# Covering 6016 tokens with blocks of 502 and 500 instead of twelve overlapping blocks of 502

## The chip, the cores and the metric

One core of a Trainium2 chip runs the whole kernel. The metric is the device time of one execution in microseconds (us), and the figure compared is the median over runs. TensorE is called PE below, VectorE DVE, ScalarE ACT, GpSimd POOL, SyncE SP. L338 is line 338 of the kernel.

## The reference, cut to what matters

Two batches of 6016 tokens with 256 channels go through attention over channels and then two gated layers:

```python
qn = q / (norm(q, axis=1) + 1e-6); kn = k / (norm(k, axis=1) + 1e-6)
s = kn.transpose(0, 2, 1) @ qn / tau          # 256 x 256 scores for each batch
a = softmax(s)
x = (v @ a).reshape(12032, 256)
h = x @ w_in                                  # 256 -> 2048
x = (h - tanh(h)) @ w_out                     # 2048 -> 256
gate = sigmoid(x @ w_gate)                    # 256 -> 1536
out = (gate * (x @ w_val)) @ w2_out           # 1536 -> 256
```

Every token is treated alike by the two layers. Tokens are therefore cut into blocks freely, and only their total counts.

## The kernel before, in words

Tokens lie along the free dimension of every tile, channels along the 128 partitions. A batch of 6016 tokens is cut into `PER_BATCH = 12` blocks of `N = 502` tokens (L32, L33). Twelve such blocks hold 6024 tokens, so the last block of a batch starts `OVERLAP = 8` tokens early (`token0`, L322 to L324): those eight tokens are computed twice, and the second result is not stored (`skip`, L371).

Two neighbouring blocks form a pair, `t = 0` and `t = 1`; there are `PAIRS = 6` pairs in a batch, numbered `i` from 0. For each batch, phase A (first layer, with the attention matrix multiplied into `w_in` beforehand) runs over the six pairs, and then phase B (second layer). Phase A writes its result to a DRAM tensor `x2_kept` of rows `N` long, and phase B reads it back. The order is batch 0 A, batch 0 B, batch 1 A, batch 1 B.

Within a pair the hidden features are worked through in quads: 8 quads in a pair of phase A, 12 in a pair of phase B. A quad does the input product of the pair with a scheme of seven products in place of eight (`m1` to `m7`), each of which calls `wide` (L599), and the output products through `narrow` (L644): four calls with two halves each in phase A, two calls with two halves each in phase B. Both call `products` (L334), which writes one product as three matmuls on L338, because every fp32 operand is kept as a high part (HI) and a low part (LO), and the terms HI·HI, LO·HI, HI·LO are summed. A quad of phase A is thus 21 + 24 = 45 matmuls, a quad of phase B 21 + 12 = 33. Each matmul has its own weight load, and each streams one row of 502 columns from `xp` (inputs) or `gp` (hidden values). Rows lie 502 x 4 = 2008 bytes apart in SBUF. Only the low-part terms read LO rows, which start 2008 bytes behind their HI rows.

Results go to PSUM: `ring` (four banks of 512) for the input products, `acc` for the output sums. `m1` starts a bank. ACT copies it to a second bank as a seed (`seed`, L850), and later products accumulate on both. ACT applies the functions and makes the high parts, DVE makes sums, differences and low parts, POOL prepares weights, and SP issues every DMA in program order: it loads the pair's `raw` tiles one pair ahead (`load_raw`, L352) and stores the evacuated `out_sb` (`store`, L365). The order of all instructions is written out by hand for each engine, with semaphores between them.

During most of batch 0's phase A, scores of batch 1 are computed between quads (`group1`). At the start, the scores of batch 0 (`group0`, L518) and the product of attention and `w_in` (`piece`, L583) come first.

Of the kernel before, what the change touches and what calls it, by code (L numbers as in the profile page):

```python
# [17 lines left out]
def attention_moe_kernel(nc, q, k, v_t, tau, w_in, w_out, w_gate, w_val, w2_out, out_t):  # L18
# [8 lines left out]
    BATCHES, SEQ, C = q.shape  # L27
    D_FF, D_FF2 = w_in.shape[1], w_gate.shape[1]
    CK = C // P
    FH = D_FF // P  # L30
    FP = D_FF2 // P
    PER_BATCH = 12  # L32
    N = (SEQ // PER_BATCH + 3) // 4 * 4 - 2  # L33
    BLOCKS = BATCHES * PER_BATCH
    OVERLAP = PER_BATCH * N - SEQ
    PAIRS = PER_BATCH // 2
    T = SEQ // P
    G = 3
    GROUPS = 16
    G1 = 2  # L40
    GROUPS1 = 24
    QUADS = {"A": FH // 2, "B": FP}
    assert CK == 2 and 0 <= OVERLAP < N <= 512 and N % 2 == 0
    assert T == G * (GROUPS - 1) + 2 == G1 * (GROUPS1 - 1) + 1
    assert FH == 16 and FP == 12 and BATCHES == 2
    HI, LO = 0, 1
# [3 lines left out]
    quads = []  # L50
# [8 lines left out]
    TOTAL = len(quads)  # L59
# [8 lines left out]
    v_v = v_t.rearrange("(k p) n -> p k n", p=P)  # L68
# [4 lines left out]
    out_v = out_t.rearrange("(k p) n -> p k n", p=P)  # L73
    x2_kept = nc.dram_tensor("x2_kept", (P, BLOCKS, CK, N), F32).ap()

    ctx = ExitStack()
    with ctx:
# [25 lines left out]
        xp = at("xp", [P, 11, 2, N], F32R, XP)  # L103
        raw = at("raw", [P, 2, CK, N], F32, RAW)
        stmp = at("stmp", [P, 2, N], F32, STMP)
        work = at("work", [P, 6, N], F32, WORK)
        gp = at("gp", [P, 4, 2, N], F32R, GP)
        out_sb = at("out_sb", [P, 2, CK, N], F32, OUT)
# [31 lines left out]
        acc = ctx.enter_context(nc.psum_tensor("acc", [P, 2, CK, 512], F32))  # L140
# [11 lines left out]
        raw_loaded = sem("raw_loaded")  # L152
        tau_loaded = sem("tau_loaded")
        stored = [sem(f"stored{t}") for t in range(2)]
# [163 lines left out]
        def place_x(g, c):  # L318

            return c + 7 if c < 4 and g % 2 else c  # L320

        def token0(block):  # L322
            b, n = divmod(block, PER_BATCH)
            return b * SEQ + n * N - (OVERLAP if n == PER_BATCH - 1 else 0)  # L324

        def layer(g):

# [6 lines left out]
        def products(out, w, x, first, last):  # L334

            terms = [(c, a, d) for c in range(len(w)) for a, d in ((HI, HI), (LO, HI), (HI, LO))]
            for n, (c, a, d) in enumerate(terms):
                ins = nc.tensor.matmul(out, w[c][a], x[c][d], start=first and n == 0,  # L338
                                       stop=last and n == len(terms) - 1, skip_group_check=True)
            return ins  # L340
# [4 lines left out]
        @block.sync  # L345
        def _(sp):
            def load_qk0(first, count, s):
                for x in range(2):
                    sp.dma_start(qk_raw[:, s, x, 0:count, :], qk_v[0][x][:, bass.ds(first, count), :])\  # L349
                      .then_inc(qk_loaded[s], 16)  # L350

            def load_raw(g):  # L352
                b, ph, i = layer(g)
                if g > 0:
                    sp.wait_ge(x_lo_done, 7 * g)
                for t in range(2):
                    n = b * PER_BATCH + 2 * i + t
                    if ph == "A":
                        sp.dma_start(raw[:, t, :, :], v_v[:, :, bass.ds(token0(n), N)]).then_inc(raw_loaded, 16)
                    else:  # L360
                        sp.wait_ge(stored[t], 16 * (2 * PAIRS * b + i + 1))
                        sp.dma_start(raw[:, t, :, :], x2_kept[:, n, :, :]).then_inc(raw_loaded, 16)

            def store(g, t):
                b, ph, i = layer(g)  # L365
                n = b * PER_BATCH + 2 * i + t
                sp.wait_ge(evacuated[t], g + 1)
                if ph == "A":
                    sp.dma_start(x2_kept[:, n, :, :], out_sb[:, t, :, :]).then_inc(stored[t], 16)
                else:  # L370
                    skip = OVERLAP if n % PER_BATCH == PER_BATCH - 1 else 0  # L371
                    sp.dma_start(out_v[:, :, bass.ds(token0(n) + skip, N - skip)], out_sb[:, t, :, skip:N])\
                      .then_inc(stored[t], 16)

            def load_win0(n):
                sp.dma_start(win0[n][:, :, :], w_in_v[:, :, n * 2 * P:(n + 1) * 2 * P]).then_inc(win0_loaded[n], 16)

            def load_win1(n):
                if n >= 3:
                    sp.wait_ge(piece_done, 8 + n - 2)  # L380
                sp.dma_start(win1[n % 3][:, :, :], w_in_v[:, :, n * 2 * P:(n + 1) * 2 * P]).then_inc(win1_loaded[n % 3], 16)

            def load_gv(b, n):
                u = unit(b, "B", n)
                wait_unit(sp, u - 2)
                both = w7_raw[:, u % 2, 0:4, :].rearrange("p (k j) c -> p k j c", j=2)
                for x in range(2):
                    sp.dma_start(both[:, :, 1 - x, :], gv_v[x][:, :, n * P:(n + 1) * P]).then_inc(w7_loaded[u % 2], 16)

            def load_wo(b, ph, j):  # L390
                u = WO_FIRST[b, ph] + j
                if u >= 2:
                    sp.wait_ge(wo_lo_done, 2 * (u - 1))
                src = w_out_v if ph == "A" else w2_out_v
                sp.dma_start(wo_raw[:, u % 2, :, :], src[:, 2 * j:2 * j + 2, :]).then_inc(wo_loaded[u % 2], 16)

            def load_qk1(g):
                if g >= 2:
                    sp.wait_ge(qk1_sq_done, g - 1)
                    sp.wait_ge(s1_done, g - 1)  # L400
                for x in range(2):
                    sp.dma_start(qk1_raw[:, g % 2, x, 0:group_count(g), :],
                                 qk_v[1][x][:, G1 * g:G1 * g + group_count(g), :]).then_inc(qk1_loaded[g % 2], 16)

            for g in range(QK_SLOTS):
                load_qk0(*group_tiles(g), g)
            sp.dma_start(tau_sb[:, :], tau.to_broadcast([P, 1])).then_inc(tau_loaded, 16)
            for g in range(QK_SLOTS, GROUPS):
                sp.wait_ge(sq_done, g - QK_SLOTS + 1)
                sp.wait_ge(s_done, g - QK_SLOTS + 1)  # L410
                load_qk0(*group_tiles(g), g % QK_SLOTS)
            load_raw(0)
            for n in range(3):
                load_win0(n)
            load_wo(0, "A", 0)
            load_wo(0, "A", 1)
            for n in range(3, FH // 2):
                load_win0(n)
            load_qk1(0)
            load_qk1(1)  # L420

            for Q in quads:
                for n in wo_units_at(Q):
                    load_wo(*n)
                if Q.q == 0 and Q.g > 0:
                    store(Q.g - 1, 0)
                    if Q.ph == "A":
                        store(Q.g - 1, 1)
                if Q.q == 1 and Q.g > 0 and Q.ph == "B":
                    store(Q.g - 1, 1)  # L430
                if Q.q == 1 and Q.g + 1 < ALL_PAIRS:
                    load_raw(Q.g + 1)
                if Q.s + 1 < TOTAL:
                    for b, ph, n in units_at(quads[Q.s + 1]):
                        if ph == "B":
                            load_gv(b, n)
                if Q.b == 0 and Q.ph == "B" and Q.i == PAIRS - 1 and 2 <= Q.q < 10:
                    load_win1(Q.q - 2)
                g = group_at(quads[Q.s - 1]) if Q.s > 0 else None
                if g is not None and g + 2 < GROUPS1:  # L440
                    load_qk1(g + 2)
            for t in range(2):
                store(ALL_PAIRS - 1, t)
            for t in range(2):
                sp.wait_ge(stored[t], 16 * ALL_PAIRS)
# [69 lines left out]
        def _(pe):  # L515
# [82 lines left out]

            def wide(Q, part, c, out, first):  # L599

                if Q.q == 0:
                    pe.wait_ge(x_lo_done, 7 * Q.g + c + 1)
                w = w7[:, place7(Q.ph, Q.q), :, part, :]
                x = xp[:, place_x(Q.g, c), :, :]
                return products(out, [(w[:, HI], w[:, LO])], [(x[:, HI], x[:, LO])], first, True)

            def m1(Q):
                if Q.s == 0:
# [35 lines left out]
            def narrow(Q, t, f, g, halves, first, last):  # L644

                if Q.i == 0:
                    pe.wait_ge(wo_lo_done, 2 * WO_FIRST[Q.b, Q.ph] + f + 1)
                for n in halves:
                    if first and n == 0:
                        pe.wait_ge(evacuated[t], Q.g)  # L650
                    w = wo[:, place_wo(f), :, n * P:(n + 1) * P]
                    ins = products(acc[:, t, n, 0:N], [(w[:, HI], w[:, LO])], [(gp[:, g, HI], gp[:, g, LO])], first, last)
                return ins

            BOTH = range(CK)
# [693 lines left out]
```

## Time and profile before

| | |
|---|---|
| Median of three runs | 2215.8 us (2214.74 to 2218.2) |
| The profiled execution, its own time | 2221.07 us |
| Its span | 2218.0 us |
| PE busy | 2203.0 us, 99% |
| DVE, ACT, POOL busy | 64%, 59%, 14% |
| Mean granted clock of PE | 0.996 |
| Matmuls on L338 | 9072 |

The span is the profiled stretch of the core, and 3.07 us lie around it. Busy time of PE counts each matmul from its start to its modelled end, and matmuls overlap, so that the mean of one (392 ns) is not its pace. The pace is read from the starts in the chain of work that ended last: there a piece such as "2.06 PE ring L338 x9" says that nine matmuls took 2.06 us from the first start to the start of what follows.

### The profile page before, as it was taken

The page shows a single profiled execution, that of the slowest core. Times are in us where ns is not written, and L with a number is a line of the kernel's source. Part 1 is how long each engine was busy: PE and PEld are TensorE (multiplying, and loading weights), DVE is VectorE, ACT ScalarE, POOL GpSimd, SP SyncE. Part 2 cuts the span into 40 slices and gives each one's busy share as a digit, 9 for nine tenths or more (in the row PEclk, how much of TensorE's full clock was granted, in tenths as well). Part 3 has the DMA queues.
Part 4 walks back from the last instruction along what each step waited for, and adds up shares of the span by engine and source line. Part 5 has one row for each costly group of instructions (what it writes and reads, how often), then busy time and mean ns, then how long its engine had stood idle before and what let it go on. Part 6 is the DMA issues. An engine that isn't in the chain of part 4 may idle for free.

```text
span 2218.0 us, 27816 instructions
## 1 busy us (share of the span) xinstructions
PE 2203.0 (99%) x9653; PEld 1824.4 (82%) x9653; DVE 1422.3 (64%) x2143; ACT 1311.8 (59%) x2202; POOL 316.8 (14%) x471
## 2 busy tenths in 40 slices
PE   9999999999999999999999999999999999999999
PEld 7788888888888888888888888888888888888887
DVE  4676666666765655666656777767776565566654
ACT  4666666566665564555556656656666555555554
POOL 0441121211560000000044000000066000000000
PEclk9899999999999999999999999999999999999999
DMA  8101211111120010110111101101112001011000
GB/s 295 51 10 63 69 39 66 48 64 64 39 66 21 18 38 0 38 38 1 62 38 52 38 1 38 38 1 38 57 40 65 30 8 38 1 38 38 1 19 19
DMA packets 56795, 93.58 MB, mean 42 GB/s; under 512 B 4432, under 2 KB 40528, under 8 KB 56656
## 3 DMA queue, kind: packets, MB, share of 16 engines
q1 hardware_dynamic: 56656, 91.82, 12.5%
q8 instruction: 76, 1.25, 0.2%
q14 instruction: 63, 0.52, 0.1%
HBM read 67.14 MB, written 24.66 MB: 41 GB/s over the span
## 4 chain that ended last, share of the span: by engine, by line
PE 98%; DMA 1%; DVE 0%; ACT 0%; POOL 0%; issue 0%; SPq 0%; ACTq 0%; DVEq 0%
PE ring L338 51%; PE acc L338 41%; PE acc L518 2%; PE ring L518 2%; PE ring L583 1%; PE acc L542 0%; PE acc L583 0%; DMA raw<-x_kept 0%; DMA qk_raw<-k 0%; POOL w L478 0%; DVE work L1178 0%; ACT out_sb L955 0%; PE ring L551 0%; POOL wo L486 0%; SPq L349 0%
## 5 line engine op out<-in xcount | busy, mean ns | idle before, releaser
L338 PE MATMUL ring<-xp,w 128*128 128x502 f32 x5040 | 1299.2, 392 | 2.1 <-DVE work L1178 2.0
L338 PEld LDWEIGHTS ring<-xp,w 128*128 128x128 f32 x5040 | 950.8, 189 | 202.0 <-DVE work L1178 3.8
L338 PE MATMUL acc<-gp,wo 128*128 128x502 f32 x4032 | 1050.3, 390 | 0.7 <-DVE gp L1224 0.4
L338 PEld LDWEIGHTS acc<-gp,wo 128*128 128x128 f32 x4032 | 761.0, 189 | 160.8 <-DVE gp L1224 1.2
L1178 DVE TENSOR_TENSOR work<-ring,work 128x502 f32<-128x502 f32 x240 | 163.3, 681 | 263.0 <-PE ring L338 261.5
L933 ACT ACTIVATE gp<-work 128x502 fp32r<-128x502 f32 x144 | 90.1, 626 | 329.9 <-DVE work L1204 329.9
L1170 DVE TENSOR_TENSOR ring<-ring,work 128x502 f32<-128x502 f32 x240 | 165.3, 689 | 178.1 <-PE ring L338 174.2
L1224 DVE TENSOR_TENSOR gp<-work,gp 128x502 fp32r<-128x502 f32 x240 | 167.5, 698 | 102.4 <-ACT gp L933 92.1
L1229 DVE TENSOR_TENSOR gp<-work,gp 128x502 fp32r<-128x502 f32 x240 | 165.5, 689 | 103.5 <-ACT gp L941 103.5
L864 ACT ACTIVATE work<-ring 128x502 f32<-128x502 f32 x240 | 141.4, 589 | 120.0 <-PE ring L338 113.9
L858 ACT ACTIVATE ring<-ring 128x502 f32<-128x502 f32 x240 | 137.5, 573 | 21.9 <-PE ring L338 1.1
L893 ACT ACTIVATE work<-ring 128x502 f32<-128x502 f32 x144 | 85.1, 591 | 97.6 <-PE ring L338 96.2
L478 POOL TENSOR_TENSOR w<-w_raw,w 128x256 fp32r<-128x256 f32 (+1 forms) x156 | 104.8, 703 | 143.7 <-ACT w L800 143.7
L486 POOL TENSOR_TENSOR wo<-wo_raw,wo 128x256 fp32r<-128x256 f32 x56 | 47.5, 869 | 520.6 <-ACT wo L813 520.6
L495 POOL TENSOR_TENSOR sq_acc<-sq_acc,qk_sq 128x256 f32<-128x256 f32 x94 | 66.4, 738 | 306.9 <-ACT qk_sq L820 306.9
L1183 DVE TENSOR_TENSOR work<-ring,work 128x502 f32<-128x502 f32 x96 | 65.4, 681 | 65.3 <-ACT work L870 65.3
L1204 DVE TENSOR_TENSOR work<-ring,work 128x502 f32<-128x502 f32 x144 | 98.1, 681 | 11.9 <-ACT work L893 1.2
L870 ACT ACTIVATE work<-ring 128x502 f32<-128x502 f32 x96 | 56.6, 590 | 79.0 <-PE ring L338 79.0
L941 ACT ACTIVATE gp<-work 128x502 fp32r<-128x502 f32 x144 | 89.8, 624 | 21.9 <-DVE work L1210 8.3
L907 ACT ACTIVATE gp<-work 128x502 fp32r<-128x502 f32 x96 | 60.1, 627 | 71.8 <-DVE work L1183 71.0
L1210 DVE TENSOR_TENSOR work<-work 128x502 f32<-128x502 f32 x144 | 99.9, 694 | 0.0
L466 POOL TENSOR_TENSOR w_raw<-w_raw 128x128 f32<-128x128 f32 x39 | 25.6, 657 | 424.4 <-DMA w_raw<-w_val 414.3
(100 smaller groups left out, 1602.5 us busy)
## 6 DMA issues: line engine op xcount, KB each, us to landing
raw<-v_t SPq DMA_DIRECT2D x24, 502.0 KB, 5.1
x_kept<-out_sb SPq DMA_DIRECT2D x24, 502.0 KB, 3.0
raw<-x_kept SPq DMA_DIRECT2D x24, 502.0 KB, 5.0
out_t<-out_sb SPq DMA_DIRECT2D x22, 502.0 KB, 3.2
wo_raw<-w_out SPq DMA_DIRECT2D x28, 256.0 KB, 3.1
qk_raw<-q SPq DMA_DIRECT2D x24, 256.0 KB, 2.6
qk_raw<-k SPq DMA_DIRECT2D x24, 256.0 KB, 2.9
qk_raw<-q SPq DMA_DIRECT2D x15, 384.0 KB, 3.8
```

The source lines that it names most:

```text
L338: ins = nc.tensor.matmul(out, w[c][a], x[c][d], start=first and n == 0, stop=last and n == len(terms) - 1, skip_group_check=True)
L478: pool.tensor_tensor(w[:, LO, a:z, :], w7_raw[:, u % 2, 1 + a:1 + z, :], w[:, HI, a:z, :].bitcast(F32), ALU.subtract).then_inc(w7_lo_done, 1)
L858: A.activation(y, x, ACT.Copy).then_inc(seeded, 1)
L864: A.activation(work[:, W5, :], banks(Q.s)[1], ACT.Copy).then_inc(m5_kept, 1)
L933: A.activation(gp[:, 1 - Q.q % 2, HI, :], work[:, W12, :], ACT.Copy).then_inc(hi12_done, 1)
L941: A.activation(gp[:, 2 + Q.q % 2, HI, :], work[:, W22, :], ACT.Copy).then_inc(hi22_done, 1)
L1170: V.tensor_tensor(m5_bank, x, work[:, W5, :], ALU.add).then_inc(u4_made, 1)
L1178: V.tensor_tensor(work[:, WH, :], banks(Q.s)[0], work[:, W5, :], ALU.add).then_inc(c22_made, 1)
L1204: V.tensor_tensor(w, banks(Q.s)[1], w, ALU.mult).then_inc(tile12_made, 1)
L1210: V.tensor_tensor(w, work[:, WH, :], w, ALU.mult).then_inc(tile22_made, 1)
L1224: V.tensor_tensor(gp[:, g, LO, :], work[:, W12, :], gp[:, g, HI, :].bitcast(F32), ALU.subtract)\
L1229: V.tensor_tensor(gp[:, g, LO, :], work[:, W22, :], gp[:, g, HI, :].bitcast(F32), ALU.subtract)\
```

## The change

Blocks of two widths cover a batch exactly. `WIDE` counts the pairs whose blocks are 502 tokens: (6016 - 12 x 500) / 4 = 4. Pairs 0 to 3 keep 502, pairs 4 and 5 take 500, and 8 x 502 + 4 x 500 = 6016. The tiles, their rows of 2008 bytes and `x2_kept` stay as they were; the matmuls and DMAs of narrow pairs touch only the first 500 columns. ACT, DVE and POOL instructions are not touched: they go on working on 502 columns, of which two hold old values in narrow pairs. `m1` (part 0) of a quad takes the wider of its own width and the next quad's, because the bank that it starts is the one that the next quad seeds and accumulates on.

```diff
-    OVERLAP = PER_BATCH * N - SEQ
+    WIDE = (SEQ - PER_BATCH * (N - 2)) // 4
...
         def token0(block):
             b, n = divmod(block, PER_BATCH)
-            return b * SEQ + n * N - (OVERLAP if n == PER_BATCH - 1 else 0)
+            return b * SEQ + sum(width(x // 2) for x in range(n))
+        def width(i):
+            return N if i < WIDE else N - 2
...
                     if ph == "A":
-                        sp.dma_start(raw[:, t, :, :], v_v[:, :, bass.ds(token0(n), N)]).then_inc(raw_loaded, 16)
+                        sp.dma_start(raw[:, t, :, 0:w], v_v[:, :, bass.ds(token0(n), w)]).then_inc(raw_loaded, 16)
                     else:
                         sp.wait_ge(stored[t], 16 * (2 * PAIRS * b + i + 1))
-                        sp.dma_start(raw[:, t, :, :], x2_kept[:, n, :, :]).then_inc(raw_loaded, 16)
+                        sp.dma_start(raw[:, t, :, 0:w], x2_kept[:, n, :, 0:w]).then_inc(raw_loaded, 16)
...
                 if ph == "A":
-                    sp.dma_start(x2_kept[:, n, :, :], out_sb[:, t, :, :]).then_inc(stored[t], 16)
+                    sp.dma_start(x2_kept[:, n, :, 0:w], out_sb[:, t, :, 0:w]).then_inc(stored[t], 16)
                 else:
-                    skip = OVERLAP if n % PER_BATCH == PER_BATCH - 1 else 0
-                    sp.dma_start(out_v[:, :, bass.ds(token0(n) + skip, N - skip)], out_sb[:, t, :, skip:N])\
-                      .then_inc(stored[t], 16)
+                    sp.dma_start(out_v[:, :, bass.ds(token0(n), w)], out_sb[:, t, :, 0:w]).then_inc(stored[t], 16)
...
             def wide(Q, part, c, out, first):
+                cols = width(Q.i)
+                if part == 0 and Q.s + 1 < TOTAL:
+                    cols = max(cols, width(quads[Q.s + 1].i))
...
-                x = xp[:, place_x(Q.g, c), :, :]
-                return products(out, [(w[:, HI], w[:, LO])], [(x[:, HI], x[:, LO])], first, True)
+                x = xp[:, place_x(Q.g, c), :, 0:cols]
+                return products(out[:, 0:cols], [(w[:, HI], w[:, LO])], [(x[:, HI], x[:, LO])], first, True)
...
-                    ins = products(acc[:, t, n, 0:N], [(w[:, HI], w[:, LO])], [(gp[:, g, HI], gp[:, g, LO])], first, last)
+                    x = gp[:, g, :, 0:width(Q.i)]
+                    ins = products(acc[:, t, n, 0:width(Q.i)], [(w[:, HI], w[:, LO])], [(x[:, HI], x[:, LO])], first, last)
```

## Rows read from the trace of the kernel before

**Rows 1.** The page, busy us of each engine, share of the span, instructions
```profile
PE 2203.0 (99%) x9653; PEld 1824.4 (82%) x9653; DVE 1422.3 (64%) x2143; ACT 1311.8 (59%) x2202; POOL 316.8 (14%) x471
```

**Rows 2.** The page, chain of work that ended last, shares by engine
```profile
PE 98%; DMA 1%; DVE 0%; ACT 0%; POOL 0%; issue 0%; SPq 0%; ACTq 0%; DVEq 0%
```

**Rows 3.** The page, groups: busy us, mean ns, idle before and its releaser
```profile
L338 PE MATMUL ring<-xp,w 128*128 128x502 f32 x5040 | 1299.2, 392 | 2.1 <-DVE work L1178 2.0
L338 PE MATMUL acc<-gp,wo 128*128 128x502 f32 x4032 | 1050.3, 390 | 0.7 <-DVE gp L1224 0.4
```

**Rows 4.** Windows of two pairs: length, busy of PE, PEld, DVE, ACT, POOL; clock; DMA
```profile
1499.17:1581.47 82.30, 82.30 (x361) 68.00 (x360) 59.14 (x92) 52.03 (x90) 0.00 (x0) 1.00 0.07 26
2026.39:2116.73 90.34, 90.34 (x397) 74.80 (x396) 54.72 (x83) 48.13 (x81) 0.00 (x0) 1.00 0.07 24
```

**Rows 5.** Chain in order of time (start us, us, what), quads of phase A
```profile
1194.07 2.06 PE ring L338 x9
1204.35 2.06 PE ring L338 x9
1214.64 2.06 PE ring L338 x9
...
1395.73 0.70 PE ring L338 x3
```

**Rows 6.** Chain in order of time, four quads of a pair of phase B
```profile
2029.98 2.06 PE ring L338 x9
...
2037.53 2.06 PE ring L338 x9
...
2042.30 0.67 PE acc L338 x3
...
2045.04 2.06 PE ring L338 x9
...
2052.59 2.06 PE ring L338 x9
```

**Rows 7.** Chain in order of time, matmuls of one column and of 256 columns
```profile
552.19 1.68 PE ring L551 x16
...
13.89 23.31 PE acc L518 x108
```

**Rows 8.** Waits of PE: us in total, times, longest us
```profile
PE ring L338 <- DVE work L1178: 2.0, 3, 1.1
PE acc L338 <- DVE gp L1224: 0.4, 2, 0.2
```

**Rows 9.** Chain in order of time, first pair of batch 0's phase B
```profile
627.23 0.34 SPq L369
...
627.67 0.38 SPq L362
...
628.09 6.62 DMA raw<-x_kept
...
634.73 0.70 DVE stmp L1143
...
636.19 0.68 DVE work L1178
```

**Rows 10.** Stores, issue on SP, ns min/median/max, first and last start
```profile
L369 SPq DMA_DIRECT2D x_kept<-out_sb x24: 326/338/343, 167.2 to 1679.6; - x24
L372 SPq DMA_DIRECT2D out_t<-out_sb x24: 372/388/389, 711.5 to 2214.8; - x24
```

**Rows 11.** The page, DMA issues: count, KB each, median us from issue to landing
```profile
raw<-v_t SPq DMA_DIRECT2D x24, 502.0 KB, 5.1
x_kept<-out_sb SPq DMA_DIRECT2D x24, 502.0 KB, 3.0
raw<-x_kept SPq DMA_DIRECT2D x24, 502.0 KB, 5.0
out_t<-out_sb SPq DMA_DIRECT2D x22, 502.0 KB, 3.2
```

More of the change, by code:

```diff
@@ L42, in attention_moe_kernel @@
     QUADS = {"A": FH // 2, "B": FP}
-    assert CK == 2 and 0 <= OVERLAP < N <= 512 and N % 2 == 0
+    assert CK == 2 and 0 <= WIDE <= PAIRS and N <= 512 and N % 2 == 0
     assert T == G * (GROUPS - 1) + 2 == G1 * (GROUPS1 - 1) + 1
@@ L357, in load_raw @@
                     n = b * PER_BATCH + 2 * i + t
+                    w = width(i)
                     if ph == "A":
-                        sp.dma_start(raw[:, t, :, :], v_v[:, :, bass.ds(token0(n), N)]).then_inc(raw_loaded, 16)
+                        sp.dma_start(raw[:, t, :, 0:w], v_v[:, :, bass.ds(token0(n), w)]).then_inc(raw_loaded, 16)
                     else:
                         sp.wait_ge(stored[t], 16 * (2 * PAIRS * b + i + 1))
-                        sp.dma_start(raw[:, t, :, :], x2_kept[:, n, :, :]).then_inc(raw_loaded, 16)
+                        sp.dma_start(raw[:, t, :, 0:w], x2_kept[:, n, :, 0:w]).then_inc(raw_loaded, 16)
             def store(g, t):
@@ L367, in store @@
                 sp.wait_ge(evacuated[t], g + 1)
+                w = width(i)
                 if ph == "A":
-                    sp.dma_start(x2_kept[:, n, :, :], out_sb[:, t, :, :]).then_inc(stored[t], 16)
+                    sp.dma_start(x2_kept[:, n, :, 0:w], out_sb[:, t, :, 0:w]).then_inc(stored[t], 16)
                 else:
-                    skip = OVERLAP if n % PER_BATCH == PER_BATCH - 1 else 0
-                    sp.dma_start(out_v[:, :, bass.ds(token0(n) + skip, N - skip)], out_sb[:, t, :, skip:N])\
-                      .then_inc(stored[t], 16)
+                    sp.dma_start(out_v[:, :, bass.ds(token0(n), w)], out_sb[:, t, :, 0:w]).then_inc(stored[t], 16)
             def load_win0(n):
```

## The prediction

> **What bounds the kernel now.** I read the page's busy times first: PE is busy for 2203.0 of 2218.0 us, while DVE stands at 64% and ACT at 59% [rows 1]. The chain of work that ended last says the same: 98% of it is PE [rows 2], and nearly all of that is line 338, in two groups of 5040 and 4032 matmuls, before which PE was idle for 2.1 and 0.7 us [rows 3]. So the kernel is a row of 9072 matmuls back to back, and its time is their number times their pace. The mean of 392 ns in the groups is no pace, since matmuls overlap. The pace I take from windows over one pair each. A pair of phase A, with 8 x 45 = 360 matmuls, lasts 82.30 us, and one of phase B, with 12 x 33 = 396, lasts 90.34 us [rows 4]. That is 228.6 and 228.1 ns for one matmul of 502 columns; PE is busy for the full window at a granted clock of 1.00, which is its 2.4 GHz level. The chain in order of time repeats it quad by quad: the group of nine that begins a quad of phase A comes every 10.28 to 10.29 us [rows 5], and 10.285 / 45 is 228.6 ns. Both products give much the same figure, so one pace serves for all.
>
> **What the change does to PE.** No matmul is removed: the twelve blocks stay twelve. What shrinks is the length of some, from 502 to 500 columns. Narrow are pairs 4 and 5 of each batch in both phases, so 2 batches x 2 pairs x (360 + 396) = 3024 matmuls. `m1` of the last quad of a narrow pair stays at 502 where a wide pair comes next; that is at the end of phase A in both batches and at the end of batch 0's phase B, three times three matmuls. So 3024 - 9 = 3015 matmuls lose two columns each.
>
> What are two columns worth? No matmul of 500 columns is in this trace, so I bound it. From above comes pure proportion: 228.6 / 502 x 2 = 0.91 ns. A line through the matmuls of one column, sixteen of which took 1.68 us or 105 ns each [rows 7], and those of 502 has the slope (228.6 - 105) / 501 = 0.247 ns, so 0.49 ns for two. At the low end lies nothing, if something other than the columns sets the pace. The one-column row speaks against that: it has the same weight load of 128 x 128 before each matmul, and it goes at less than half the pace of 502 columns. So neither the weight load nor the issue holds the pace at 228.6 ns. The score matmuls speak against it as well: 108 records of 256 columns in plain fp32 take 23.31 us or 215.8 ns each [rows 7], which is faster than 228.6 with just as many weight loads. The columns set the pace, then, and I take the upper value, 0.91 ns, because a straight line down to one column would need the floor of 105 ns to be part of every matmul, and weight loads overlap the matmuls (PEld is busy for 68.00 us in a window in which PE is busy throughout [rows 4]). The term is 3015 x 0.91 = 2.75 us; with 0.49 it is 1.5 us.
>
> The Trainium skill, "TensorE: Matmul & The Clock Gate", section on the back-to-back issue gap, gives N / 2.4 + 2.5 ns for a warm matmul. By that rule 502 columns take 211.7 ns, which this trace doesn't confirm (228.6), and two columns are 0.83 ns, with which the term would be 2.5 us.
>
> There is one doubt about a smooth pace. With the same 502 columns and the same instructions, quads of phase B come alternately 7.55 and 7.51 us apart (starts at 2029.98, 2037.53, 2045.04, 2052.59) [rows 6]; what alternates in the program is the slot of `gp` that they read. The difference is 0.04 / 33 = 1.2 ns for a matmul, more than the gain I count on. Groups of three range from 0.67 us [rows 6] to 0.70 us [rows 5], so from 223 to 233 ns for each matmul. Where a row lies matters, therefore, and where it ends may matter too. The change moves ends and not starts. I count nothing for it in the sum and keep plus or minus 1.2 ns for it, 3015 x 1.2 = 3.6 us to either side.
>
> **ACT, DVE, POOL.** Their instructions stay at 502 columns, so nothing is gained there and nothing lost. A quad of a narrow pair gets shorter for them by 45 x 0.91 = 0.04 us. In the windows DVE is busy for 59.14 of 82.30 us in phase A and ACT for 52.03 [rows 4]; this slack covers it. PE's waits on DVE come to 2.0 us in three and 0.4 us in two places [rows 8], and even if all of them lay in narrow pairs they could grow by no more than the columns saved in front of them, some hundredths of a us.
>
> **DMAs.** `x2_kept` and `raw` hold the two channel halves of a block as 1004 floats in one run. In a narrow block the run breaks into two of 500. That makes the store to `x2_kept` and the load from it like those to `out_t` and from `v_t`, which already come as two runs. The issue on SP then goes from 338 to about 388 ns for a store [rows 10]; landing goes from 3.0 to about 3.2 us for a store and from 5.0 to about 5.1 us for a load [rows 11]. Such transfers are 8 stores and 8 loads. The other narrow transfers (8 loads of `v_t`, 8 stores of `out_t`) keep their form and are 0.4% shorter. All loads are issued a pair ahead, 82 us or more, and mostly not late. In one place in each batch the chain goes through a load: in the first pair of phase B the load of the second waits on SP behind the stores of the last pair of phase A. There the store is issued at 627.23, the load at 627.67, it lands 6.62 us after 628.09, DVE starts on it at 634.73, only then comes its next work for PE at 636.19, and PE stands still [rows 9]. The store just before is a narrow one after the change. Its issue costs SP 0.05 us more, and its longer transfer, which shares the engines with the load, up to 0.2 us more. What is queued behind it on SP are the two loads and the weights' loads; who waits is DVE's `sum1`, and behind that in DVE's order the sum that PE needs. I take 0.12 us for each batch, 0.25 in all, with 0 and 0.7 as bounds (the upper one is a load that comes later by a whole store issue of 0.34 us in each batch). The last stores of the kernel carry 500 columns in place of 502 and 494, at the end of the chain: under 0.01 us.
>
> **The sum.** 2.75 - 0.25 = 2.5 us less. Against the profiled execution this is 2221.07 - 2.5 = 2218.6 us, its span 2215.5. That execution was 5.3 us above the median of the runs, so the median becomes 2215.8 - 2.5 = 2213.3 us, 0.11% less. What a measurement of this kernel can tell from no change is about 0.2%, or 4.4 us.
>
> **Rivals.**
>
> *The pace does not follow the columns.* If another limit sets 228.6 ns, such as traffic on the operands, two columns bring nothing and only the stores' 0.25 us stays: 2216.0 us. For it speaks that plain columns at 2.4 GHz would be 209 ns, so that 19 ns of each matmul have another source; against it, both rows of 7. 12%.
>
> *Operands are read in pieces longer than a column.* HI rows start at multiples of 16 bytes here, LO rows 8 bytes further, since rows are 2008 bytes apart. A row of 2008 bytes touches 126 pieces of 16 bytes from either start, a row of 2000 bytes touches 125 from an aligned start and 126 from the other. Two of three matmuls read HI rows, so 2010 matmuls would save four columns' time, 1.82 ns, and the rest nothing: 3.66 - 0.25 = 3.4 us less, 2212.4 us. The different paces by place speak for some such grain [rows 5, 6]; nothing shows its size. 10%. The Trainium skill names such a grain, 16-byte cachelines, in "SBUF — State Buffer", in the part on SBUF cachelines; no row here shows them.
>
> *A row that ends elsewhere frees the matmul of part of its 19 ns.* If 2000 bytes suit the reads and narrow matmuls go at the best pace seen in a group of three, 223 ns, each gains 5.3 ns beyond the mean: 16.0 - 0.25 = 15.7 us less, 2200.1 us. For it: the spread of paces at equal length [rows 5, 6]. Against it: a pace that shifts by 5 ns in all positions at once is seen nowhere; whole quads differ by 1.2 ns. 9%.
>
> *The same with the other sign, slower than before.* It may be that the reads of a moving row and of the next weights get in each other's way, and that where rows end decides which meet. If then the narrow matmuls fall to the worst pace of a group, 233 ns, each loses 4.7 ns: 14.2 + 0.25 = 14.4 us more, 2230.2 us. Its place are the four narrow pairs in each batch; it decides from a mean of about 228.7 ns there (slower than before at all), and shows as slower by over 0.2% from 230.0 ns. For and against it stand the same rows as for the last. 7%.
>
> The change can't miss what it says: fewer columns are written into 3015 instructions.
>
> **How the numbers follow.** The forecast has 62%, the rivals 12, 10, 9 and 7%. The likeliest case's own range is 2213.3 plus or minus 3.6 us, and most of it lies closer, since 1.2 ns was seen for a change of slots and not of all rows. The range that holds the time 8 times in 10 takes in the first two rivals and leaves out the last two: 2209.0 to 2217.3 us. Faster by over 0.2% (below 2211.4) is the third rival with its 9%, and a part of the forecast and of the second rival through the places of row ends and the spread of three runs, 12%: 21%. Slower by over 0.2% is the last rival, 7%. Within 0.2% remain 72%.
>
> **What would show it.** In the profile after, windows over pairs 4 and 5 are to be 360 x 0.91 = 0.33 us shorter in phase A (82.30 to 81.97) and 396 x 0.91 = 0.36 us in phase B (90.34 to 89.98), with windows of pairs 1 to 3 unchanged, which tells columns from all else. Groups of ACT and DVE keep their means. The narrow stores to `x2_kept` show issues near 388 ns, and the load in the first pair of phase B lands up to 0.2 us later, with PE's wait there longer by as much. I'm wrong if narrow pairs shorten by less than 0.1 us or by over 0.8 us, or if wide pairs move.

## The result, and the profile after

The changed kernel takes 2213.65 us (median of 22 runs, 2210.84 to 2217.72) against 2216.77 us for the kernel before, timed beside it: 3.1 us less, a ratio of 0.9984 with a 95% interval of 0.9978 to 0.9990. The forecast was 2.5 us less.

The profiled execution took 2214.91 us with a span of 2212.9 us. The page gives busy times first, then the groups of matmuls (busy us, mean ns, idle before):

```profile
PE 2197.1 (99%) x9653; PEld 1820.7 (82%) x9653; DVE 1421.5 (64%) x2143; ACT 1313.9 (59%) x2202; POOL 318.2 (14%) x471
...
L343 PE MATMUL ring<-xp,w 128*128 128x502 f32 (+1 forms) x5040 | 1296.2, 392 | 2.8 <-DVE work L1188 2.7
...
L343 PE MATMUL acc<-gp,wo 128*128 128x502 f32 (+1 forms) x4032 | 1049.8, 389 | 0.7 <-DVE gp L1239 0.4
```

They answer to [rows 1, 3]: as many instructions, PE shorter by 5.9 us, and its idle time before the matmuls of the input products up from 2.1 to 2.8 us. The spans differ by 5.1 us, more than the medians, so a part must be scatter. It is found by windows. These are batch 1's pair 3 (wide) and pairs 4 and 5 (narrow) in phase A, and pair 4 in phase B; the columns are length, busy time of PE, PEld, DVE, ACT and POOL with counts, clock, DMA share, GB/s:

```profile
1417.12:1499.45 82.33, 82.33 (x362) 67.97 (x360) 59.14 (x92) 52.11 (x89) 0.00 (x0) 1.00 0.07 26
1499.45:1581.13 81.68, 81.68 (x362) 67.70 (x360) 59.08 (x92) 52.14 (x89) 0.00 (x0) 1.00 0.07 26
1581.13:1662.74 81.61, 81.61 (x362) 67.72 (x361) 64.00 (x91) 57.33 (x99) 39.92 (x54) 1.00 0.23 68
2026.00:2116.11 90.11, 90.11 (x398) 74.54 (x396) 54.72 (x83) 48.00 (x82) 0.00 (x0) 1.00 0.07 24
```

Each window runs from the first matmul of a pair's first quad to that of the next pair's. The windows of [rows 4] lay 4 us earlier than such borders; cut at the borders the same two pairs of the kernel before give 82.30 and 90.34 us again. Its pairs 3 and 5 of phase A are these:

```profile
1420.96:1503.30 82.34, 82.34 (x362) 67.97 (x360) 59.13 (x92) 52.02 (x89) 0.00 (x0) 1.00 0.08 26
1585.60:1667.94 82.34, 82.34 (x362) 67.97 (x360) 64.26 (x91) 57.09 (x99) 39.91 (x54) 1.00 0.23 67
```

A difference of 0.04 us between pairs 4 and 5 of the kernel before goes with the slots of `xp`: pairs of odd number keep their first four inputs in other slots (`place_x`). Odd pairs are therefore compared with odd ones below, and even with even. Wide pairs are as long as they were. Narrow pairs are shorter by 0.62 and 0.73 us in phase A here, and by 0.23 and 0.31 in phase B. With batch 0's (0.34, 0.70, 0.23, 0.39) the eight come to 3.56 us (before rounding), or 1.18 ns for each of 3015 matmuls.

The rest of the span lies in three places. The opening scores went faster in this execution; the chain in order of time of the kernel before and of the kernel after (start us, us, what):

```profile
2.12 6.37 DMA qk_raw<-k
8.54 40.31 PE acc L518 x174
```

```profile
2.12 6.48 DMA qk_raw<-k
8.64 37.82 PE acc L523 x174
```

That is 2.5 us in a part that the change doesn't touch. Two things went the other way: PE's wait in the first pair of batch 0's phase B rose from 1475 to 1779 ns between starts, and in batch 1's phase B two starts are 416 and 726 ns apart that were 263 and 230. The waits (engine line, what it waited for, us in total, times, longest us) show the loads behind it. This is DVE's first sum of a new pair in the kernel before, line 1143, and then in the changed one, where it is line 1153:

```profile
DVE stmp L1143 <- DMA raw<-x_kept: 5.6, 7, 2.1
```

```profile
DVE stmp L1153 <- DMA raw<-x_kept: 8.7, 9, 2.4
```

### The profile page after: what moved, and what is told of

It reads as the page before. It is cut to its first block, busy times and chain, and to the rows that moved or that the text cites. A ratio compares the mean times of both kernels' runs of the same rounds, so it can differ in the third digit from the quotient of the medians.

```text
span 2212.9 us, 27816 instructions
## 1 busy us (share of the span) xinstructions
PE 2197.1 (99%) x9653; PEld 1820.7 (82%) x9653; DVE 1421.5 (64%) x2143; ACT 1313.9 (59%) x2202; POOL 318.2 (14%) x471
## 4 chain that ended last, share of the span: by engine, by line
PE 98%; DMA 1%; DVE 0%; ACT 0%; POOL 0%; issue 0%; SPq 0%; DVEq 0%; ACTq 0%
PE ring L343 51%; PE acc L343 41%; PE acc L523 2%; PE ring L523 2%; PE ring L588 1%; PE acc L547 0%; PE acc L588 0%; DMA raw<-x_kept 0%; DMA qk_raw<-k 0%; POOL w L483 0%; DVE work L1188 0%; ACT out_sb L965 0%; PE ring L556 0%; POOL wo L491 0%; SPq L354 0%
## 5 line engine op out<-in xcount | busy, mean ns | idle before, releaser
L343 PE MATMUL ring<-xp,w 128*128 128x502 f32 (+1 forms) x5040 | 1296.2, 392 | 2.8 <-DVE work L1188 2.7
L343 PE MATMUL acc<-gp,wo 128*128 128x502 f32 (+1 forms) x4032 | 1049.8, 389 | 0.7 <-DVE gp L1239 0.4
```

## The experiments

Where nothing waits, a pair's window repeats to 0.03 us from kernel to kernel if widths and rows are the same, so one profiled execution answers a question about the pace of matmuls. "Pace" below is a pair's window, or the median quad's length where a window holds a wait, divided by its matmuls.

### What of it is the DMAs, what the matmuls

**One run for x2_kept.** Edit to the changed kernel:

```diff
-                        sp.dma_start(raw[:, t, :, 0:w], x2_kept[:, n, :, 0:w]).then_inc(raw_loaded, 16)
+                        sp.dma_start(raw[:, t, :, :], x2_kept[:, n, :, :]).then_inc(raw_loaded, 16)
...
-                    sp.dma_start(x2_kept[:, n, :, 0:w], out_sb[:, t, :, 0:w]).then_inc(stored[t], 16)
+                    sp.dma_start(x2_kept[:, n, :, :], out_sb[:, t, :, :]).then_inc(stored[t], 16)
```

> The changed kernel, but x2_kept stored and loaded as one run of 1004 floats in narrow blocks too. If splitting the run costs what I put down for it (0.25 us over both batches), this is 0.1 to 0.5 us below the changed kernel, the issue of a narrow store falls from 371 to 338 ns, and PE's wait in the first pair of batch 0's phase B goes from 1779 back to about 1475 ns. Narrow pairs keep their shorter windows (81.6 to 81.7 us in phase A). Rival: that wait, and the new ones of 416 and 726 ns in batch 1's phase B, are scatter of DMA landings and have nothing to do with the split; then they come out anywhere between 0.3 and 1.8 us here too, and the median stays within 0.3 us of the changed kernel's 0.9984.

2213.80 us, ratio 0.9984 (0.9975 to 0.9993): the changed kernel's. The wait in batch 0 was 1476 ns again, and narrow pairs kept their windows (81.68, 81.61, 90.11). Stores issued in at most 343 ns, those of the changed kernel in up to 377. Here is the kernel with one run, then the changed one:

```profile
L376 SPq DMA_DIRECT2D x_kept<-out_sb x24: 326/338/343, 164.9 to 1674.2; - x24
```

```profile
L376 SPq DMA_DIRECT2D x_kept<-out_sb x24: 326/339/377, 164.8 to 1674.4; - x24
```

Landing got longer too. These are the changed kernel's wide and narrow stores, with the median us from issue to landing; the eight narrow ones landed in 2.9 us in the kernel before and in the one with undivided runs:

```profile
x_kept<-out_sb SPq DMA_DIRECT2D x16, 502.0 KB, 3.0
x_kept<-out_sb SPq DMA_DIRECT2D x8, 500.0 KB, 3.5
```

**Matmuls of 502 again, DMAs as changed.**

```diff
-                cols = width(Q.i)
+                cols = N
...
-                    x = gp[:, g, :, 0:width(Q.i)]
+                    x = gp[:, g, :, :]
...
```

> The changed blocks and DMAs, but every matmul at 502 columns again (two columns of old values in narrow pairs). If the whole gain is in the matmuls' columns, all pair windows go back to those of before (82.30 and 90.34 us), and the time is that of before plus 0 to 1 us (ratio 1.0000 to 1.0005). Rival: part of the gain comes from shorter DMAs or from no overlap; then the ratio stays below 0.9995.

2216.64 us, ratio 0.9998 (0.9990 to 1.0007). The windows of batch 1's narrow pairs are back to the hundredth, those of batch 0 to 0.02 us; here pair 4 of batch 1 in both phases:

```profile
1500.97:1583.27 82.30, 82.30 (x361) 68.00 (x360) 59.14 (x92) 52.04 (x89) 0.00 (x0) 1.00 0.07 26
2028.00:2118.34 90.34, 90.34 (x397) 74.80 (x396) 54.71 (x83) 48.10 (x82) 0.00 (x0) 1.00 0.07 24
```

So the windows' gain is the matmuls' columns and nothing else. This kernel has the split stores and loads, and its wait in batch 0's phase B is 1476 ns, as before. Later kernels with undivided runs had longer ones there: 1824 ns with rows of 2016 bytes in `xp` alone, 1776 ns with widths of 504 and 496. In batch 1's phase B, where the changed kernel has 416 and 726 ns, undivided runs came with 851 ns (`gp` at 2048 bytes, pair 2) and 646 ns (`gp` at 2016, pair 3). The longer waits of the changed kernel's trace therefore don't follow the split; I take them for scatter of landings. What does follow it, in the chain through batch 0's wait, is 0.03 us for the store's issue (0.34 to 0.37) and 0.03 us for the load's (0.38 to 0.41). A cost of the split below some tenths of a us is not excluded.

### What a column is worth

**Six widths in one kernel**, one for each pair:

```diff
+    MM = [502, 500, 498, 496, 488, 480]
...
-                cols = width(Q.i)
+                cols = MM[Q.i]
...
```

> Leaves out columns: matmuls of pairs 0 to 5 have 502, 500, 498, 496, 488, 480 columns, rows 2008 bytes apart as before. One look gives the pace for each width. Smooth theory (each column 0.42 to 0.46 ns): windows of phase A fall by 0.30 to 0.33 us for every 2 columns, so 82.3, 82.0, 81.7, 81.3, 80.0, 78.7 us. Theory of steps (place where a row ends): they fall unevenly, with 1.8 ns a matmul (0.65 us) at 500 and little or nothing at 498, and low-part rows, 8 bytes off a multiple of 16, take most of a step.

Windows of batch 1's phase A, pairs 1 to 5 (500 to 480 columns); with 502 they are 82.30 to 82.34:

```profile
1235.73:1317.29 81.56, 81.56 (x362) 67.72 (x360) 59.12 (x92) 52.00 (x89) 0.00 (x0) 1.00 0.07 26
1317.29:1398.93 81.64, 81.64 (x361) 67.92 (x360) 58.86 (x92) 52.00 (x89) 0.00 (x0) 1.00 0.07 26
1398.93:1480.16 81.23, 81.23 (x361) 67.84 (x360) 58.87 (x92) 52.01 (x89) 0.00 (x0) 1.00 0.07 26
1480.16:1559.58 79.42, 79.42 (x362) 67.63 (x360) 58.50 (x92) 51.97 (x89) 0.00 (x0) 1.00 0.08 27
1559.58:1638.16 78.58, 78.58 (x362) 67.70 (x360) 63.17 (x92) 56.84 (x99) 40.71 (x54) 1.00 0.23 70
```

Over the whole way, 22 columns bring 3.76 us or 0.475 ns a column, near the 0.455 of pure proportion (480 columns go at 218.3 ns, and 218.3 / 480 is 0.455). But the way is uneven: the first two columns bring 0.78 us, the next two nothing, the two after that 0.41. Neighbouring widths lie in an odd and an even pair here, so a step also holds the change of slots. Within even pairs 500 columns (the changed kernel's pair 4, 81.68) and 498 (81.64) differ by 0.04 us, so that much of the unevenness is of the widths. A slope can't be read between neighbours.

**The same with rows 2016 bytes apart** in all tiles:

```diff
-        ROW = N * 4
+        ROW = 504 * 4
...
-        xp = at("xp", [P, 11, 2, N], F32R, XP)
+        xp = at("xp", [P, 11, 2, 504], F32R, XP)[:, :, :, 0:N]
...
```

> The same widths by pair, with the rows of all tiles 2016 bytes apart, so that no row starts 8 bytes off a multiple of 16 (high rows start at a multiple of 64, low rows 32 further or on one). If the odd start of low rows is what makes matmuls slow and what 500 columns relieve, the 502-column pair is quicker here than 82.3 us and 500 gives it only the smooth 0.3 us or less. If starts don't matter and only the length does, the windows equal those of the other sweep within 0.1 us.

Pairs 0 to 2 (502, 500, 498) of batch 1's phase A:

```profile
1149.71:1231.59 81.88, 81.88 (x362) 67.83 (x361) 60.37 (x92) 55.66 (x97) 19.68 (x28) 1.00 0.11 35
1231.59:1313.14 81.55, 81.55 (x362) 67.65 (x360) 59.08 (x92) 52.00 (x89) 0.00 (x0) 1.00 0.08 26
1313.14:1394.77 81.63, 81.63 (x362) 68.12 (x361) 59.00 (x92) 51.99 (x89) 0.00 (x0) 1.00 0.08 26
```

Its 502-column pair is quicker than before (226.67 ns in its median quad against 228.60; the window holds a wait), and 500 and 498 columns cost what they cost with rows of 2008. So in phase A what 500 columns relieve in the old layout, another spacing of rows relieves at 502 as well.

### Which rows, and which part of a row

**Cut low rows only, or high rows only.** `products` takes the pair's number, all else at 502:

```diff
-                ins = nc.tensor.matmul(out, w[c][a], x[c][d], start=first and n == 0,
+                u = N - 2 if i is not None and d == (None, LO, HI)[i // 2] else N
+                ins = nc.tensor.matmul(out[:, 0:u], w[c][a], x[c][d][:, 0:u], start=first and n == 0,
```

> Leaves out two columns of some terms: rows of 2008 bytes, 502 columns in pairs 0 and 1, 500 columns for low rows only (a third of the matmuls) in pairs 2 and 3, 500 for high rows only in pairs 4 and 5. If low rows carry the gain, as the comparison of the two traces suggests (a low row 3.2 ns quicker, a high row 0.3), pairs 2 and 3 of phase A take 81.6 to 81.9 us and pairs 4 and 5 stay within 0.15 of 82.3. If length is all, pairs 2 and 3 get a third of the gain (82.1) and pairs 4 and 5 two thirds (81.9).

Phase A of batch 1: pairs 2 and 3 with short low rows, then 4 and 5 with short high rows.

```profile
1332.31:1414.46 82.15, 82.15 (x361) 68.08 (x360) 59.06 (x92) 52.02 (x89) 0.00 (x0) 1.00 0.08 26
1414.46:1496.64 82.18, 82.18 (x361) 68.13 (x360) 59.08 (x92) 52.02 (x89) 0.00 (x0) 1.00 0.07 26
1496.64:1578.16 81.52, 81.52 (x362) 67.66 (x361) 58.92 (x92) 52.00 (x89) 0.00 (x0) 1.00 0.08 26
1578.16:1659.85 81.69, 81.69 (x362) 67.64 (x361) 64.00 (x91) 57.14 (x99) 40.04 (x54) 1.00 0.23 68
```

My expectation fell. I had taken the differences of start to start, matmul by matmul, from the two traces, and found them at the low rows; the cut of low rows alone brings 0.15 us, and the cut of high rows alone 0.78 and 0.65, about as much as the cut of all (0.62, 0.73). In phase B's pair 4 the cut of high rows alone brings 0.39 us (90.34 to 89.95) where the cut of all brought 0.23. My reading is that what a matmul saves shows up at its neighbour's start, so that the delay belongs to the sequence; single records, in any case, don't say which operand makes it.

**Where a row of the same length starts.** Again `products` takes the pair's number, all else at 502:

```diff
-                ins = nc.tensor.matmul(out, w[c][a], x[c][d], start=first and n == 0,
+                a0, u = ((0, 502), (2, 502), (2, 502), (4, 502), (4, 502), (0, 498))[i]
+                ins = nc.tensor.matmul(out[:, a0:u], w[c][a], x[c][d][:, a0:u], start=first and n == 0,
```

> Leaves out columns: rows of 2008 bytes, pair 0 columns 0 to 501, pairs 1 and 2 columns 2 to 501 (500 of them, the end where the kernel before has it), pairs 3 and 4 columns 4 to 501 (498), pair 5 columns 0 to 497. If only length counts, 2 to 501 gives the windows that 0 to 499 gave (82.3 to 81.6 us in phase A), and 4 to 501 that of 0 to 497 (81.6). If it is the end of a row, 2 to 501 and 4 to 501 gain no more than 0.3 and 0.6 us. If it is the start, 2 to 501 differs between high and low rows, since it moves high rows off a multiple of 16 and low rows onto one.

Pairs 1 to 3 of batch 1's phase A (columns 2 to 501 twice, then 4 to 501):

```profile
1249.17:1330.68 81.51, 81.51 (x362) 67.76 (x360) 58.91 (x92) 52.03 (x89) 0.00 (x0) 1.00 0.08 26
1330.68:1412.59 81.91, 81.91 (x362) 67.89 (x360) 58.73 (x92) 52.05 (x89) 0.00 (x0) 1.00 0.08 26
1412.59:1494.28 81.69, 81.69 (x361) 67.79 (x360) 59.00 (x92) 52.05 (x89) 0.00 (x0) 1.00 0.08 26
```

A row needn't end earlier for the gain: 500 columns gain 0.83 and 0.39 us although they end where the old rows ended. Columns 0 to 499 had gained 0.73 to 0.78 in odd pairs and 0.62 in an even one, so start and end shift the gain by up to 0.23 us a pair. But length doesn't order the figures either: two columns less (4 to 501) gain 0.65 us in pair 3, below the 0.83 of pair 1.

This also closes the rival of pieces of 16 bytes. It had fitted the cut of low or high rows alone in kind (high rows, at multiples of 16, carry the gain), and its 1.21 ns a matmul, 2010 x 1.82 / 3015, is close to the 1.18 measured. But from column 2 the high rows start 8 bytes off and would save no piece, only the low rows would, for 120 x 1.82 = 0.22 us a pair; measured are 0.83 and 0.39. The 16-byte lines of the Trainium skill ("SBUF — State Buffer", SBUF cachelines), counted in this simple way, are thus not what sets the pace here.

### Whether ACT and DVE make the 19 ns beyond plain columns

**ACT and DVE at half width** in batch 1, on the kernel before: a wrapper around both engines cuts every operand of 502 columns to 256 there.

```diff
-            A = nc.scalar
+            A = Cut(nc.scalar, N)
...
+                A.on = Q.b == 1
...
```

> The kernel before, with the rows that ACT and DVE work on in batch 1 cut from 502 to 256 columns (their work on the other columns is left out; matmuls stay at 502). It asks where the 19 ns of each matmul beyond 502 columns at 2.4 GHz come from. If ACT and DVE get in the way of PE's reads or writes, batch 1's wide pairs drop from 82.30 and 90.34 us towards 75 and 83, or at least by 0.5 us. If the matmul stream with its weight loads makes them by itself, the windows of batch 1 stay at 82.30 to 82.34 and 90.30 to 90.34 us to within 0.05, as batch 0's do, and only waits at the end of the kernel shorten (by under 2 us).

Pairs 3 and 4 of batch 1's phase A, and pair 4 of its phase B:

```profile
1418.12:1500.46 82.34, 82.34 (x362) 67.97 (x360) 35.81 (x91) 33.38 (x89) 0.00 (x0) 1.00 0.07 26
1500.46:1582.76 82.30, 82.30 (x362) 68.00 (x360) 35.79 (x91) 33.38 (x89) 0.00 (x0) 1.00 0.07 26
2026.40:2116.75 90.35, 90.35 (x398) 74.80 (x397) 34.54 (x84) 30.62 (x81) 0.00 (x0) 1.00 0.07 24
```

DVE falls from 59 to 36 us a pair and ACT from 52 to 33, and PE's window doesn't move by more than 0.01 us. DMA traffic doesn't move it either: pair 5 of the kernel before has 67 GB/s and 40 us of POOL beside it, pair 3 has 26 GB/s and no POOL, and both take 82.34 us. So the 19 ns come with the stream of matmuls and weight loads itself. How they divide between the two isn't shown; no run takes the weight loads away.

### Rows at another distance, timed

All of these keep the changed widths and write `x2_kept[:, n, :, :]` whole, unless told otherwise. Their wide pairs are compared with the kernel before, their narrow ones with the changed kernel.

**Rows of 2016 bytes in all tiles** (the layout edit above).

> The changed kernel with rows 2016 bytes apart (and x2_kept moved as one run). In the sweep 502 columns went at 226.67 ns in phase A with these rows and at 228.60 with rows of 2008; in phase B 227.2 against 228.1. If where rows lie is what costs, this kernel gains 4320 x 1.9 + 4752 x 1.0 = 13 us on the kernel before, in every pair and not only in narrow ones: 2203 to 2205 us, ratio 0.993 to 0.995. Rival: the sweep's kernels ran faster by less work on other engines or by their own clock, and rows matter little; then this stays at 0.998.

2206.52 us, ratio 0.9954 (0.9942 to 0.9967). 13 us were expected; 11.1 came between the medians, 10.2 by the ratio. (The moves of `x2_kept` are not one run here, whatever the expectation says: in SBUF, rows of 502 columns lie 504 apart in `raw` and `out_sb`, and all its stores are issued in 366 to 377 ns.) Pairs 2, 3 (wide) and 4 (narrow) of batch 1's phase A:

```profile
1328.54:1410.15 81.61, 81.61 (x362) 67.75 (x360) 58.98 (x92) 52.09 (x89) 0.00 (x0) 1.00 0.08 26
1410.15:1491.96 81.81, 81.81 (x361) 67.78 (x360) 59.01 (x92) 52.09 (x89) 0.00 (x0) 1.00 0.08 26
1491.96:1573.63 81.67, 81.67 (x362) 67.68 (x361) 59.06 (x92) 52.07 (x89) 0.00 (x0) 1.00 0.08 26
```

The expectation came from even pairs alone (81.61). Odd pairs gain only 0.53 us. And with these rows the narrow pair 4 is no shorter than the wide pair 2 (81.67 against 81.61); two columns less are worth 0.25 us in odd pairs of phase A (81.81 to 81.56) and 0.39 us in even ones of phase B (89.94 to 89.55).

**In gp alone:** the same edit with only `gp` at 504 columns a row.

```diff
-        gp = at("gp", [P, 4, 2, N], F32R, GP)
+        gp = at("gp", [P, 4, 2, 504], F32R, GP)[:, :, :, 0:N]
```

> The changed widths (x2_kept moved as one run), with rows 2016 bytes apart in gp alone; xp, raw, work and out_sb keep 2008. If each moving row costs by its own place, the matmuls that read gp (24 of 45 in phase A, 12 of 33 in B) take their share of what rows of 2016 brought in all tiles: wide pairs of phase A 81.9 to 82.0 us (from 82.30; 81.61 with all), of phase B 90.1 to 90.2 (from 90.3; 90.0 with all), ratio 0.996 to 0.998. Rival: the relation of successive rows decides, and a mix of both spacings brings nothing or costs; then wide pairs stay at or above 82.3 and 90.3.

**In xp alone:** the same edit to `xp`, and `RAW` behind it moved.

> The same with rows 2016 bytes apart in xp alone (21 of 45 and 21 of 33 matmuls). By place: wide pairs of phase A about 82.0 us, of phase B about 90.1, and the gains of this kernel and of the one with gp alone add up to those with all tiles (0.45 to 0.7 us in a pair of phase A). Rival as before: the gains don't add up; one of them is zero or has the other sign.

Ratio 0.9982 (0.9973 to 0.9992) with gp, 0.9955 (0.9940 to 0.9970) with xp: nearly all of it is xp. Pairs 2 and 3 of batch 1's phase A, gp first:

```profile
1337.58:1419.74 82.16, 82.16 (x361) 67.90 (x360) 59.09 (x92) 52.03 (x89) 0.00 (x0) 1.00 0.07 26
1419.74:1502.10 82.36, 82.36 (x361) 67.99 (x360) 59.04 (x92) 52.04 (x89) 0.00 (x0) 1.00 0.07 26
```

```profile
1333.34:1415.19 81.85, 81.85 (x361) 67.90 (x360) 58.91 (x92) 52.04 (x89) 0.00 (x0) 1.00 0.08 26
1415.19:1496.86 81.67, 81.67 (x362) 67.91 (x361) 58.96 (x92) 52.06 (x89) 0.00 (x0) 1.00 0.08 26
```

In the even pair 0.14 and 0.45 make 0.59 of the 0.69 with all tiles. In the odd pair xp alone gives 0.67, more than the 0.53 with all tiles, and gp alone costs 0.02. In wide pairs of phase B gp alone costs 0.08 and 0.16 us (90.42 and 90.46), and its ratio can't be told from the changed kernel's 0.9984. Gains by share of the matmuls, as I had put them, were wrong, and they don't simply add.

**xp at 2016 and gp at 2048 bytes:** as before, with `gp` at 512 columns a row.

> xp at rows of 2016 bytes and gp at 2048, so that each row of gp starts at the same place in a 32- and 64-byte piece. If aligned starts are what helps, this equals or beats rows of 2016 everywhere (wide pairs of phase A 81.6 us or less, ratio 0.9954 or less). If it is an irregular matter of which rows follow each other, it may go to either side by 0.5 us a pair.

2205.22 us, ratio 0.9943 (0.9928 to 0.9957). Wide pairs of phase A take 81.67 to 81.69 us, of phase B 89.69 to 89.77. Its interval overlaps that of 2016 everywhere (0.9942 to 0.9967), so whether it beats that is not settled by time; its wide pairs of phase B are 0.23 to 0.27 us shorter. Pairs 3, 4 and 5 of batch 1's phase A, then 3 and 4 of its phase B (3 is wide, 4 and 5 are narrow):

```profile
1411.49:1493.16 81.67, 81.67 (x362) 67.74 (x360) 59.00 (x92) 51.97 (x89) 0.00 (x0) 1.00 0.07 26
1493.16:1574.77 81.61, 81.61 (x361) 67.65 (x360) 59.03 (x92) 51.99 (x89) 0.00 (x0) 1.00 0.07 26
1574.77:1656.63 81.86, 81.86 (x362) 67.64 (x360) 63.72 (x91) 56.80 (x99) 40.09 (x54) 1.00 0.22 68
1927.75:2017.52 89.77, 89.77 (x398) 74.47 (x396) 54.67 (x83) 48.04 (x82) 0.00 (x0) 1.00 0.07 24
2017.52:2107.30 89.78, 89.78 (x397) 74.47 (x396) 54.67 (x83) 47.99 (x82) 0.00 (x0) 1.00 0.07 24
```

In this layout two columns less bring next to nothing: 0.08 us in the even pair of phase A (81.69 to 81.61), a loss of 0.19 in the odd one, and a loss of 0.09 in the even pair of phase B (89.69, in batch 0, to 89.78). What the change gains is thus a matter of the layout that it meets.

**Widths of 504 and 496**, rows of 2016, which the tiles now fill:

```diff
-    N = (SEQ // PER_BATCH + 3) // 4 * 4 - 2
+    N = 504
...
-    WIDE = (SEQ - PER_BATCH * (N - 2)) // 4
+    WIDE = (SEQ - PER_BATCH * (N - 8)) // 16
...
-            return N if i < WIDE else N - 2
+            return N if i < WIDE else N - 8
...
```

> Blocks of 504 and 496 tokens, 8 x 504 + 4 x 496 = 6016, tiles of 504 columns, so rows are 2016 bytes apart and every row has a whole number of 32-byte pieces. If the pace goes in steps of 8 columns, 504 costs what 502 does with these rows (226.7 ns in phase A, 227.2 in B) and 496 costs 224.3 to 224.4 ns: 21 us less than the kernel before, 2195 to 2198 us, ratio 0.990 to 0.992. Smooth theory (0.45 ns a column, no steps): the sum of columns is that of the other kernel with these rows, so its time is that one's within 1 us, ratio 0.993 to 0.995. ACT and DVE have two columns more, off the path.

2202.29 us, ratio 0.9932 (0.9918 to 0.9946): 15.4 us below the median of the kernel before, the lowest ratio of all, though its interval overlaps those of the other kernels with `xp` at 2016 bytes. Pairs 2, 3 and 4 of phase A and pair 4 of phase B, batch 1:

```profile
1328.40:1410.28 81.88, 81.88 (x362) 67.64 (x360) 59.15 (x92) 52.13 (x89) 0.00 (x0) 1.00 0.07 26
1410.28:1492.19 81.91, 81.91 (x362) 67.65 (x360) 59.11 (x92) 52.15 (x89) 0.00 (x0) 1.00 0.07 26
1492.19:1573.15 80.96, 80.96 (x361) 67.73 (x360) 58.87 (x92) 52.10 (x89) 0.00 (x0) 1.00 0.07 26
2016.79:2105.50 88.71, 88.71 (x397) 74.34 (x396) 54.34 (x83) 47.56 (x82) 0.00 (x0) 1.00 0.07 24
```

The steps of 8 columns that I expected are not there: 504 columns cost 0.27 and 0.10 us more a pair of phase A than 502 with the same rows, so 21 us didn't come. The smooth theory missed too, since the sum of columns is the same and 496 columns gain more than that costs: 0.71 us against 500 in pair 4 of phase A and 0.84 in pair 4 of phase B. On the same chip, the version with 502 and 500 took 2206.52 us (2205.80 to 2208.49) and this one 2200.80 to 2203.16, so it is ahead by 4.2 us between medians of five runs each; the spans of one execution each differ by 2.7.

## Why the prediction was right, point by point

- **What bounds the kernel.** Right. PE ran back to back before and after; ACT and DVE at half width changed nothing in its windows.
- **3015 matmuls lose two columns.** Right: wide pairs unchanged, all eight pairs with 500 columns shorter, by 0.23 to 0.73 us and so inside the bounds of 0.1 and 0.8 that I had set, and the windows go back when the matmuls do.
- **Two columns are worth 0.91 ns, 2.75 us in all.** Right in sign, low in size, and near the mark partly by luck. Measured are 1.18 ns and 3.56 us. The slope that I took from proportion holds over 22 columns (0.475 ns each), but not for two: phase A gave 2.39 us where 1.3 were forecast, phase B 1.16 where 1.4 were, and the two misses partly cancel. For each matmul that is 1.7 to 2.0 ns in batch 1's phase A and 0.6 to 0.8 in its phase B. The narrow windows that I announced (81.97 and 89.98) were accordingly 0.3 us too long in phase A and 0.13 too short in phase B. The difference is what goes with placement, for which I kept plus or minus 1.2 ns and counted nothing. With `xp` at 2016 and `gp` at 2048 bytes a row the same two columns bring about nothing, so neither 0.91 nor 1.18 ns can be carried to another layout.
- **The two rows that were to show that columns set the pace.** They show less than I read. Score matmuls of 256 columns at 215.8 ns go at 0.84 ns a column, so they say that weight loads and issue don't hold a matmul at 228.6 ns, but nothing on the worth of a column of the products.
- **The 0.83 ns by the rule of the Trainium skill** ("TensorE: Matmul & The Clock Gate", back-to-back issue gap) would have been 2.5 us; the trace is further from it than from proportion, as its pace of 228.6 ns is from 211.7.
- **0.25 us for split stores and loads.** Not shown as a cost in time. The issue did get longer (366 to 377 ns for a narrow store, 388 forecast), and landing by more than I said (3.5 us, 3.2 forecast). But the two timed kernels without and with undivided runs have the same ratio, and long waits turn up with and without the split. Of the 0.12 us for each batch, the chain in batch 0 shows 0.06.
- **Rivals.** "The pace does not follow the columns" fell, for this layout, when the matmuls went back to 502 and the gain went with them, and in general by the sweep of widths down to 480. "Pieces longer than a column" gave 3.4 us, close to what came, and fell when rows started two columns later. The two rivals of row ends, faster by 5.3 ns or slower by 4.7 ns a matmul, were right only in that placement moves the pace by more than a column does; that the end of a row does it is not borne out, and their sizes were far too large.
- **Sum.** 2.5 us forecast, 3.1 between medians, 3.56 by the eight windows. The difference between the last two is within the interval (2.2 to 4.9 us from the ratio).

What stays open is the rule by which placement acts. It acts on PE's stream of matmuls and weight loads, and mostly through `xp`; neither row starts alone nor row ends alone order the figures, and no model of mine gives all of them.

## What to carry to other kernels

When one engine runs back to back, cut its work by the unit it is paid in, here columns, and read the gain from windows that hold nothing but it: these repeat to hundredths of a microsecond while whole runs scatter by several. Before shaving two columns, try the distance between rows: 8 bytes more a row brought about twice what the change did (from ratio 0.9984 to 0.9954), with no less work. Then measure the shaving again in the new layout, since its gain there may be another or none. Widths of 504 and 496 brought some more; that this is because they are multiples of 8 is not shown. Don't assign a delay to an operand from start-to-start differences; cut that operand alone and look.

## What the runs showed of the hardware that was not expected

- At a granted clock of 1.00, matmuls of 502 columns with a weight load each go at 226.5 to 228.8 ns in the mean of a pair, depending on the phase and on where the rows lie (226.5: 89.69 us for 396, `xp` at 2016 and `gp` at 2048; 228.8: 82.36 us for 360, `gp` alone at 2016). From start to start they range from 220 to 237 ns within a pair, and the same position repeats to 1 ns: so for all of pair 2 of batch 1's phase A in the kernel before, the changed one and the three edits of them with its layout.
- That pace is the same with DVE busy for 59 or 36 us of 82 and ACT for 52 or 33, and with 26 or 67 GB/s of DMA beside it.
- 498 and 500 columns cost the same in phase A (81.64 and 81.56 us a pair) with rows 2008 bytes apart, while the step from 496 to 488 brings 1.81 us (0.63 ns a column) and that from 488 to 480 only 0.84 us (0.29 ns). With rows 2016 bytes apart the same two steps are 1.09 and 1.41 us. Each step goes from an odd to an even pair or back, so slots have a part in it.
- Shortening two of three matmuls can gain as much as shortening all three (0.78 and 0.65 us against 0.62 and 0.73), or more (0.39 against 0.23 in phase B).
- What two columns less are worth depends on the distance between rows. In even pairs of phase A they bring 0.62 us with rows of 2008 bytes, 0.08 with `xp` at 2016 and `gp` at 2048, and nothing with 2016 in all tiles.
